# Attention followed by a SoLU projection: the first weight matrix loaded and split in pieces among the last heads, the second one loaded in pieces, and tile 0 of the projections begun inside the last head

## The diff under test

Pieces of the weights, and a new order around the last head.

`w_in` is loaded in four pieces ahead of the loads of keys 28 to 31, and `g_ln` right behind them, on a semaphore of its own. VectorE splits the four pieces one at a time, each behind one low part of the last head (0, 2, 4, 6), where the kernel before splits two ahead of low part 0 and two behind low part 4. TensorE makes the first half of tile 0's `h` inside the last head, before its scores 14 to 17, and the second half first thing in the step behind it. In that step VectorE takes the maximum of tile 0, then the low part of tile 1's `x`, then the normalisation of tile 0. `w_out` comes in four pieces, and ScalarE starts on a piece as it lands. GpSimd fetches tile 1 right behind tile 0.

```diff
@@ sync: load(n)
+                if isinstance(n.i, int) and HEADS - UH <= n.j < HEADS:
+                    t = n.j - (HEADS - UH)
+                    sp.dma_start(w_in_raw[:, t, :], w_in[t * P:(t + 1) * P, :]).then_inc(w_loaded, 16)
+                if isinstance(n.i, int) and n.j == HEADS:
+                    sp.dma_start(g_sb[:, :], g_ln.rearrange("(t p) -> p t", p=P),
+                                 allow_slow_non_contiguous=True).then_inc(g_loaded, 16)
...
-            sp.dma_start(w_in_raw[:, :, :], w_in.rearrange("(t p) f -> p t f", p=P)).then_inc(w_loaded, 16)
-            sp.dma_start(g_sb[:, :], g_ln.rearrange("(t p) -> p t", p=P),
-                         allow_slow_non_contiguous=True).then_inc(w_loaded, 16)
-
             sp.wait_ge(scored, KT * HEADS)
-            sp.dma_start(w_out_raw[:, :, :], w_out.rearrange("(t p) n -> p t n", p=P)).then_inc(wo_loaded, 16)
+            for c in range(KF // 2):
+                sp.dma_start(w_out_raw[:, 2 * c:2 * c + 2, :],
+                             w_out.rearrange("(t p) n -> p t n", p=P)[:, 2 * c:2 * c + 2, :]).then_inc(wo_loaded[c], 16)
@@ gpsimd: step(n)
-                begin_projections(n, 1)
                 low_part(n - 1, 2)
                 low_part(n - 1, 3)
                 begin_projections(n + 1, 0)
+                begin_projections(n + 1, 1)
                 begin_projections(n, 2)
@@ scalar, behind the heads
-            act.wait_ge(wo_loaded, 16)
+            act.wait_ge(g_loaded, 16)
             for t in range(KF):
+                if t % 2 == 0:
+                    act.wait_ge(wo_loaded[t // 2], 16)
@@ vector
-            def begin_projections(n, part):
-
-                if part in (0, 1) and last_head(n):
-
-                    dve.wait_ge(w_loaded, 32)
+            def split_w(t):
+
+                if t == 0:
+                    dve.wait_ge(w_loaded, 16 * KD)
                     dve.wait_ge(k_turned, NCH * HEADS)
                     dve.wait_ge(q_turned, NCH * HEADS // 2)
...
+            def begin_projections(n, part):
+
+                if part in (6, 7, 8, 9) and last_head(n):
+                    split_w(part - 6)
@@ vector: step(n)
-                begin_projections(n, 3)
-                begin_projections(n, 5)
-                begin_projections(n, 4)
                 low_part(n, 2)
+                begin_projections(n, 7)
...
                 low_part(n, 4)
+                begin_projections(n, 8)
                 reduce_scores(n + 2, 0)
                 reduce_scores(n + 2, 1)
                 reduce_scores(n + 2, 2)
-                begin_projections(n, 1)
                 begin_projections(n, 2)
...
                 low_part(n, 6)
+                begin_projections(n, 9)
...
                 low_part(n, 8)
+                begin_projections(n, 3)
+                begin_projections(n, 4)
+                begin_projections(n, 5)
                 normalize(n - 1)
-                begin_projections(n + 1, 0)
...
                 low_part(n + 1, 0)
+                begin_projections(n + 1, 6)
@@ tensor: step(n)
+                begin_projections(n - 1, 2)
+                begin_projections(n, 3)
                 turn_k(n + 1, 2)
                 score(n, 0)
...
-                begin_projections(n - 1, 1)
-                begin_projections(n, 3)
                 score(n, 3)
-                begin_projections(n - 1, 2)
                 weigh_values(n - 1, 0)
...
                 score(n, 13)
                 begin_projections(n + 1, 0)
                 score_for_max(n + 2, 2)
+                begin_projections(n, 1)
                 weigh_values(n - 1, 9)
```

More of the change, by code:

```diff
@@ L170, in build @@
         w_loaded = sem("w_loaded")
-        wo_loaded = sem("wo_loaded")
+        g_loaded = sem("g_loaded")
+        wo_loaded = [sem(f"wo_loaded{c}") for c in range(KF // 2)]
         consts = sem("consts")
@@ L789, in low_x @@
                                         ALU.subtract).then_inc(x_low_done, 1)
-            def begin_projections(n, part):
-                if part in (0, 1) and last_head(n):
-                    dve.wait_ge(w_loaded, 32)
+            def split_w(t):
+                if t == 0:
+                    dve.wait_ge(w_loaded, 16 * KD)
                     dve.wait_ge(k_turned, NCH * HEADS)
                     dve.wait_ge(q_turned, NCH * HEADS // 2)
[L798 to L803, removed]
+                raw = w_in_raw[:, t, :]
+                nc.vector.tensor_copy(wi_high[:, t, :], raw).then_inc(w_high_done, 1)
+                dve.wait_ge(w_high_done, t + 1)
+                nc.vector.tensor_tensor(wi_low[:, t, :], raw, wi_high[:, t, :].bitcast(fp32),
+                                        ALU.subtract).then_inc(wi_ready, 1)
+            def begin_projections(n, part):
+                if part in (6, 7, 8, 9) and last_head(n):
+                    split_w(part - 6)
                 if part == 2 and last_head(n):
```

## The computation

```python
# q, k, v: (4, 8, 1152, 64); w_in: (512, 1024); w_out: (1024, 512)
q_pool = q.reshape(B, H, S // 2, 2, D).mean(axis=3)            # 576 queries a head
scores = (q_pool @ k.T) / sqrt(D);  scores -= max(scores)
attn = exp(scores) / (sum(exp(scores)) + 1e-9)
x = (attn @ v) -> (2304, 512)
h = x @ w_in
e = exp(h - max(h));  solu = h * e / (sum(e) + 1e-9)
ln = (solu - mean) / sqrt(var + 1e-6) * g_ln
out = ln @ w_out                                              # (2304, 512)
```

## Where the time went without the edit

| | before |
|---|---|
| median of 3 runs | 769.22 us |
| profiled execution, its own time | 768.24 us |
| its span in the trace | 766.4 us |
| TensorE busy | 706.2 us (92%) |
| VectorE busy | 580.6 us (76%) |
| ScalarE busy | 507.5 us (66%) |
| GpSimd busy | 370.1 us (48%) |
| mean granted TensorE clock | 0.988 |

### One profiled run, no edit

One profiled execution on the slowest core, in us unless ns is written; L12 is line 12 of the kernel. 1 busy time (PEld: TensorE's weight loads), 2 busy tenths in 40 slices (PEclk: granted clock), 3 DMA queues, 4 the chain that ended last, 5 costly groups with the idle time before them and its releaser, 6 DMA issues.

```text
span 766.4 us, 21230 instructions
## 1 busy us (share of the span) xinstructions
PE 706.2 (92%) x7496; PEld 598.1 (78%) x7496; DVE 580.6 (76%) x1106; ACT 507.5 (66%) x924; POOL 370.1 (48%) x343
## 2 busy tenths in 40 slices
PE   2999999999999999999999999957899999999996
PEld 1578888888888878888888888846688888888884
DVE  5688988988989889889888898846755556565552
ACT  3499889899898988998989989845232322222421
POOL 2576866767758667677586675531101010100000
PEclk9999999999999999999999999979999999999998
DMA  4342343224323432233234213133011010101011
GB/s 154 93 111 64 87 113 83 80 65 113 100 62 94 104 80 77 71 108 99 62 97 115 65 31 71 27 111 111 3 25 27 15 27 14 27 14 28 14 28 28
DMA packets 41797, 51.68 MB, mean 67 GB/s; under 512 B 24672, under 2 KB 24672, under 8 KB 41760
## 3 DMA queue, kind: packets, MB, share of 16 engines
q1 hardware_dynamic: 41760, 51.18, 25.4%
HBM read 32.51 MB, written 4.72 MB: 49 GB/s over the span
## 4 chain that ended last, share of the span: by engine, by line
PE 61%; ACT 13%; DVE 12%; issue 11%; DMA 2%; SPq 1%; ACTq 0%; DVEq 0%; POOL 0%; POOLq 0%
PE h_ps L1002 13%; PE y_ps L1124 12%; PE st_ps L947 8%; PE smax_ps L923 7%; PE st_ps L948 5%; PE pv_ps L970 4%; PE pv_ps L972 4%; PE pv_ps L971 4%; DVE chunk_max L690 3%; ACT p_high L534 3%; DVE p_low L717 3%; ACT qT_low L520 2%; ACT p_pool L554 2%; PE zt_ps L1104 2%; ACT qT_high L524 2%
## 5 line engine op out<-in xcount | busy, mean ns | idle before, releaser
L690 DVE TENSOR_REDUCE chunk_max<-smax_ps 128x1 f32<-128x384 f32 (+1 forms) x480 | 248.0, 549 | 26.6 <-PE smax_ps L923 19.4
L430 POOL TENSOR_TENSOR p_low<-p_pool,p_high 128x576 f16<-128x576 f32 x128 | 164.6, 1291 | 132.4 <-ACT p_pool L554 132.4
L534 ACT ACTIVATE p_high<-st_ps 128x576 f16<-128x576 f32 x288 | 188.1, 653 | 56.6 <-PE st_ps L948 54.6
L947 PE MATMUL st_ps<-qT_high,kT_both 128*128 128x288 f32 x576 | 184.1, 333 | 19.7 <-DVE p_low L717 17.5
L923 PE MATMUL smax_ps<-kT_both,qT_high 128*128 128x384 f32 (+1 forms) x480 | 169.5, 384 | 2.8 <-DVE chunk_max L690 2.1
L948 PE MATMUL st_ps<-qT_low,kT_one 128*128 128x288 f32 x576 | 163.5, 297 | 0.0
L970 PE MATMUL pv_ps<-v_parts,p_high 128*128 128x65 f16 x1440 | 159.3, 194 | 4.2 <-DVE x_all L751 4.2
L971 PE MATMUL pv_ps<-v_parts,p_high 128*128 128x64 f16 x1440 | 157.2, 193 | 0.0
L972 PE MATMUL pv_ps<-v_parts,p_low 128*128 128x65 f16 x1440 | 156.3, 194 | 0.0
L970 PEld LDWEIGHTS pv_ps<-v_parts,p_high 128*128 128x128 f16 x1440 | 130.0, 98 | 29.9 <-issue 12.7
L947 PEld LDWEIGHTS st_ps<-qT_high,kT_both 128*128 128x128 f32 x576 | 109.5, 190 | 42.5 <-DVE p_low L717 30.7
(11 more groups left out here) (86 smaller groups left out, 1237.4 us busy)
## 6 DMA issues: line engine op xcount, KB each, us to landing
k_raw<-in_k SPq DMA_DIRECT2D x32, 288.0 KB, 3.4
q_raw<-in_q SPq DMA_DIRECT2D x16, 576.0 KB, 4.4
v_raw<-in_v SPq DMA_DIRECT2D x32, 288.0 KB, 3.3
kT_one<-kT_both SPq DMA_DIRECT2D x32, 288.0 KB, 4.2
out<-y_sb SPq DMA_DIRECT2D x36, 128.0 KB, 2.3
qT_high<-qT_high SPq DMA_DIRECT2D x15, 288.0 KB, 3.1
qT_low<-neg_max SPq DMA_DIRECT2D x128, 0.5 KB, 2.0
w_in_raw<-in_w_in SPq DMA_DIRECT2D x1, 2048.0 KB, 7.9
```

The source lines that it names most:

```text
L430: nc.gpsimd.tensor_tensor(weights_of(p_low, r, t), p_pool[:, s, :], weights_of(p_high, r, t), ALU.subtract).then_inc(pool_low, 1)
L534: nc.scalar.activation(weights_of(p_high, r, t).rearrange("p (g c) -> p g c", g=2), scores_of(n, t), ACT.Exp, scale=SM_SCALE)
L690: nc.vector.reduce_max(chunk_max[0:rows, m.j % 2, j, c:c + 1], smax_ps[(NCH * QT * m.j + o) % 2][0:rows, 0:CW], AX.X).then_inc(smax_reduce ...
L947: nc.tensor.matmul(bank, kT_both[:, r, keys], qT_high[:, s, queries], start=True, stop=False)
```

## On the chip

The kernel now needs 0.85% less time.

The changed kernel takes 762.23 us (median of 4 runs, 761.75 to 762.78) where the kernel before takes 768.99 us (median of 4): a ratio of 0.9915, 95% interval 0.9898 to 0.9932. That is 6.8 us of the 11.3 us that were forecast. The profiled execution took 762.14 us, its span is 760.3 us, 6.1 us shorter than before.

The account below looks back on a forecast made before the run. The prediction took TensorE's waits between about 500 and 550 us as the bound: 7.7 + 2.3 + 4.0 + 1.5 = 15.5 us removed, less 1.5 and 2.7, about -11.3 us, giving 758.0 us, range 753.0 to 763.0.

Parts of the forecast that it names:

- TensorE's 7.7 us wait for low part 0: Last head: TensorE waits 7.7 us while VectorE awaits the load and splits two pieces; the wait was to go whole.
- the first half of `h` inside the last head costs 1 to 2 us of waiting: Last head: the fourth split holds the first half of h, before scores 14 to 17; 1 to 2 us of new waiting.
- the waits for tile 1's `xT_low` (4.0 us): Behind the last head: TensorE waits 4.0 us for xT_low, queued behind tile 0's normalisation; the wait was to go.
- the slow clock behind it (1.5 us): After that idle time twelve matmuls of h take 4.58 us instead of 3.03 us; the 1.5 us was to go.
- 2 to 3 us come back at `y`: At y: VectorE has about 7 us of work left, TensorE 4 us; a new wait gives back 2 to 3 us.
- The sum: Whole kernel: 15.5 us removed, less 1.5 us for h and 2.7 us at y, about -11.3 us.
- 14.0 us of waits: TensorE's waits to be removed: 7.7 us for low part 0, 2.3 us for splits and xT_low, 4.0 us for tile 1's xT_low.
- 4.2 us back: New waits subtracted from the gain: 1.5 us in the last head for h and 2.7 us at y.
- the loads ahead of the row maxima might hold back the scores: Heads 24 to 28: 0.5 MB pieces delay scores 2 us a head; part of the slower case, near 771 us, chance 0.03.
- `w_out` in pieces is worth nothing: Load of w_out: moving it into pieces gains nothing, as ScalarE is late anyway.

## Review

### Why the prediction was right, and where its sum was off

The main cause of the gain is that VectorE's work on the first weight matrix no longer stands in front of the last head's low parts: the early loads and the spread splits, without the rest of the change, gave 760.01 us against 768.65 us. The forecast was 758.0 us in a range up to 763.0 us; the measured 762.23 us lies in the range, near its upper end. With only the loads changed (`w_in` and `g_ln` early, `w_out` in pieces) the kernel took 766.41 us against 769.35 us; spreading the four splits one behind each low part as well gave the 760.01 us (the two pairs were measured on two chips). The whole change gave 762.23 us: it is slower than that core of it, because it also begins tile 0's `h` inside the last head, and that alone costs 3.9 us (with that half of `h` put back behind the last head the kernel took 758.34 us). The rest of the new order, behind the head, is not shown to gain: the ratios of 0.9885 and 0.9857 without and with it have overlapping intervals (0.9869 to 0.9902, 0.9838 to 0.9875).

| kernel | median | ratio to the kernel before |
|---|---|---|
| early loads only | 766.41 us | 0.9956 |
| and splits spread | 760.01 us | 0.9885 |
| and the new order behind the head | 758.34 us | 0.9857 |
| and half of `h` inside the head (the change) | 762.23 us | 0.9915 |

- **That TensorE's 7.7 us wait for low part 0 goes: right.** Low part 0 starts at 503.73 us instead of 511.46 us. The prediction credited the 7.7 us whole, though. A split now stands in front of low part 4, which waits behind it until 510.84 us, and TensorE waits 2.3 us for it; that wait was not in the sum. With the load put back to its old time the kernel took 764.78 us, so early loading is worth 2.6 us (2.9 us by the ratios to the kernel before on each chip) even where the splits are spread. With the splits put back in pairs it took 768.18 us, so spreading them is worth 5.9 us (5.0 us by the ratios) even where the load is early.
- **That the first half of `h` inside the last head costs 1 to 2 us of waiting: the mis-sized step.** It cost 3.9 us, by the run that puts it back. The prediction looked for a wait on the fourth split. The trace has another: TensorE stands 2.1 us, until `xT_low` is done at 514.47 us, which VectorE makes only after the third split. Behind that wait the granted clock is 0.50 (1.2 GHz), so the twelve matmuls take 5.46 us where they took 3.03 us before; scores 14 to 17 wait behind all of it. The wait is not what brought the clock down, or not alone: with that half of `h` put back there is no wait in front of it, and the clock still falls behind the wait for low part 4 (0.68 from 510.9 to 516.2 us). But there only scores and weighed values run under it, and both halves of `h` take 5.67 us at a clock of 1.00. The last scores are no earlier than before (522.30 against 522.00 us): the time that the early load and the spread splits free inside the head is spent there on `h`, and shows only in that half of `h` being done when the head ends.
- **That the waits for tile 1's `xT_low` (4.0 us) and the slow clock behind it (1.5 us) go, and 2 to 3 us come back at `y`: right as waits, off as time.** The wait at `y` is 2.5 us. But it too is followed by a low clock (0.56 from 540.3 to 544.0 us), and `y` takes 7.31 us where it took 5.47 us. With VectorE's old order put back alone, the wait for `xT_low` returned with 3.6 us, `y` started 2.25 us later and ran its 5.49 us again, and `y` ended only 0.43 us later; the kernel took 763.42 us, with an interval that overlaps the changed kernel's, so no loss is shown. A wait had been moved more than removed, and the clock's price, which the prediction took off in one place, came back in the other.
- **The sum.** From the predicted -11.3 us, 3.9 in place of 1.5 us for half of `h` and 1.8 us (7.31 - 5.47) for `y` at the low clock make -7.1 us; measured were -6.8 us. That this comes so near is in part luck: half of `h` costs 3.3 us by the traces of the two kernels and 4.5 us by their ratios to the kernel before, and the 2.3 us at low part 4 are not in it. TensorE's own time from 503.6 us to the end of the first `y` splits the miss without these terms. The forecast took 14.0 us of waits out and put 4.2 us back, net 9.8 us; TensorE stands still 7.4 us less (14.9 us before, 7.5 us after), so 2.4 us were missed there, about the wait for low part 4. The forecast also took 1.5 us off for the slow clock; TensorE takes 1.4 us longer over the same matmuls (35.1 and 36.5 us), so 2.9 us were missed there. The stretch is 6.0 us shorter in place of 11.3 us.
- **That the loads ahead of the row maxima might hold back the scores: not seen.** TensorE's waits from 380 to 500 us, the stretch of all these loads, are the same in both traces to 0.1 us.
- **That `w_out` in pieces is worth nothing** agrees with the trace after, where ScalarE works through the eight `wo_high` without a gap from 528.38 us on and VectorE comes to them only at 534.17 us; no run changed it alone.

### What to carry to other kernels

Spread side work over an in-order engine's stream so that each piece stands behind an instruction that others wait for, not in front of it; here that was worth about 5.5 us, and loading early without it 2.9 us. Before filling a busy stage with work of the next, check that its last operand is ready at that place, and at which clock the matrix engine comes to it: here 2.1 us of standing and 5.46 us of matmuls at half clock held everything behind. When a wait is removed, follow the engine to its next wait, and price the work behind it at both clocks.

### What the runs showed of the hardware that was not expected

The splits of the last head lengthen beside GpSimd, and not only the two-input subtraction that the trace before had shown so (2.19 us in place of 1.23 us): a cast with one input, 0.68 us elsewhere, took 1.77 us. GpSimd's timeline of the kernel after stands beside it: its low part ran from 507.73 to 509.12 us, and the cast, issued at 507.90 us, ended at 509.67 us, about as if it began when GpSimd was done (509.12 + 0.68 = 509.80 us). It goes the other way too: the low part that GpSimd began at 509.91 us, inside a subtraction of VectorE (509.70 to 510.93 us), took 2.15 us in place of about 1.3 us.

```profile
504.87 1.35 POOL L435 TENSOR_TENSOR p_low<-p_pool,p_high 128x576 f16<-128x576 f32 x1 [1.11 <-ACT p_pool L559]
507.73 1.39 POOL L435 TENSOR_TENSOR p_low<-p_pool,p_high 128x576 f16<-128x576 f32 x1 [1.50 <-ACT p_pool L559]
509.91 2.15 POOL L435 TENSOR_TENSOR p_low<-p_pool,p_high 128x576 f16<-128x576 f32 x1 [0.80 <-ACT p_pool L559]
```

The Trainium skill, page "SBUF — State Buffer", section "Who interferes with whom", says that a VectorE copy or cast in a two-port mode contends with GpSimd for one pair of ports, which the one that issues first holds for its whole instruction while the other blocks in full, and that a VectorE operation with two inputs in SBUF contends with a GpSimd instruction that reads SBUF. These three rows and the lengthened splits (2.19 us, 1.77 us) agree with it; whether the cast ran in such a mode no row shows, and no run here took GpSimd's work away.

The granted clock did not answer every wait alike. Behind the 2.5 us wait in front of the first `y` it went from 1.00 to 0.56, and with the half of `h` put back behind the head a wait of 2.6 us was followed by 7.31 us for `y` as well. But the 2.3 us wait of the kernel before in front of `h` was followed by twelve matmuls in 3.03 us at a clock of 1.00, and the same wait with only the loads changed by 4.53 us at 0.63 (521.2 to 525.8 us). What made the difference no run here shows.
